# State update of linear attention: one matmul for each pair of heads, or one for each head in alternate column halves

## What was changed

Each pair's 128x128 matmul becomes two, one for each head: the 64 columns of decayed k of one head are stationary, its own 64 columns of v are moving, and the result goes to the head's 64 partitions. The heads of a pair lie in the two column halves of the array in turn. The blocks off the diagonal are no longer written. The semaphore rises twice for each update, and the two engines that wait for it count so.

```diff
                 if u >= 2:
-                    pool.wait_ge(s["update_ps"], u - 1)
+                    pool.wait_ge(s["update_ps"], 2 * (u - 1))
...
-                dve.wait_ge(s["update_ps"], u + 1)
+                dve.wait_ge(s["update_ps"], 2 * (u + 1))
...
                 for pair in range(HP):
-                    c = slice(pair * P, (pair + 1) * P)
-                    mm = pe.matmul(psU[:, c], lhsT=kdec[u % 2][:, c], rhs=kv_sb[t % RING][:, 1, c], start=True, stop=True)
-                mm.then_inc(s["update_ps"], 1)
+                    for a in range(2):
+                        c = slice(pair * P + a * DH, pair * P + (a + 1) * DH)
+                        mm = pe.matmul(psU[DH * a:DH * (a + 1), c], lhsT=kdec[u % 2][:, c], rhs=kv_sb[t % RING][:, 1, c],
+                                       start=True, stop=True)
+                        if pair == HP - 1:
+                            mm.then_inc(s["update_ps"], 1)
```

## The computation

```python
def _attn_ref(q, k, v, lam):
    ...
    kv_state = np.zeros((B, H, D, D), dtype=np.float32)
    for b in range(nb):
        sl = slice(b * block, (b + 1) * block)
        qb, kb, vb = (q[:, :, sl], k[:, :, sl], v[:, :, sl])
        intra = np.einsum('bhic,bhjc->bhij', qb, kb) * Dmask[None]
        intra = np.einsum('bhij,bhjd->bhid', intra, vb)
        inter = np.einsum('bhid,bhde->bhie', qb * lam_pow[None], kv_state)
        out[:, :, sl] = intra + inter
        kb_dec = kb * rev_pow[None]
        kv_state = lam_block[None, :, None, None] * kv_state + np.einsum('bhsd,bhse->bhde', kb_dec, vb)
    return out
```

## Where the time went without the edit

| | |
|---|---|
| time, median of 3 (lowest to highest) | 467.52 us (466.86 to 469.54) |
| profiled execution: its time, its span | 468.0 us, 466.2 us |
| its mean granted TensorE clock | 0.977 of full speed |
| busy: TensorE, weight load, VectorE, ScalarE, GpSimd | 95%, 86%, 57%, 42%, 20% |
| chain that ended last: TensorE, DMA, VectorE | 90%, 4%, 2% |

### One profiled run, no edit

How to read it: one execution, slowest core, us unless ns; L and a number is a source line. 1 busy time by engine, 2 the same in 40 slices (tenths; PEclk the granted TensorE clock), 3 DMA queues, 4 the chain that set the end, 5 groups by cost and what they waited for, 6 DMA issues and landing times.

```text
span 466.2 us, 8128 instructions
## 1 busy us (share of the span) xinstructions
PE 443.0 (95%) x2877; PEld 398.9 (86%) x2878; DVE 265.7 (57%) x423; ACT 193.7 (42%) x306; POOL 94.7 (20%) x104
## 2 busy tenths in 40 slices
PE   8999995799999999999999992999999999999997
PEld 7898894698989898989898981998899889889985
DVE  6886967562929292929292925975344345525401
ACT  1244330245454545454545433876336244633400
POOL 5257632401414141414141410000000000000000
PEclk9999999789999999999999996899999999999999
DMA  8999951280747565746567405300000010000001
GB/s 302 403 408 376 350 218 46 69 287 33 264 188 257 195 247 206 259 191 257 193 240 299 157 22 177 117 0 17 30 25 0 22 45 0 12 33 22 0 24 45
DMA packets 27416, 70.35 MB, mean 151 GB/s; under 512 B 3136, under 2 KB 3136, under 8 KB 27392
## 3 DMA queue, kind: packets, MB, share of 16 engines
q1 hardware_dynamic: 22416, 57.68, 33.6%
q0 software_dynamic: 2816, 9.18, 5.3%
q10 hardware_dynamic: 2160, 3.18, 1.8%
HBM read 59.27 MB, written 10.75 MB: 150 GB/s over the span
## 4 chain that ended last, share of the span: by engine, by line
PE 90%; DMA 4%; DVE 2%; POOL 1%; issue 1%; SPq 1%; ACT 0%; POOLq 0%; DVEq 0%
PE bank L1026 25%; PE bank L1028 25%; PE bank L1027 25%; PE bank L955 2%; PE bank L965 2%; PE bank L944 2%; PE bank L931 2%; PE bank L973 2%; DMA kv_sb<-in_kv_dram 2%; PE bank L1037 2%; PE bank L980 1%; PE bank L1096 1%; DMA keep<-y_dram 1%; POOL slot_col L410 1%; DMA x_tok<-x_dram,slots 1%
## 5 line engine op out<-in xcount | busy, mean ns | idle before, releaser
L1026 PE MATMUL bank<-xh,wh 128*128 128x256 f32 x256 | 73.2, 286 | 2.4 <-issue 2.4
L794 DVE TENSOR_TENSOR wl<-raw,wh 128x1024 fp32r<-128x1024 f32 x64 | 73.4, 1219 | 1.9 <-ACT wh L497 1.9
L1027 PE MATMUL bank<-xl,wh 128*128 128x256 f32 x256 | 73.2, 286 | 0.0
L1028 PE MATMUL bank<-xh,wl 128*128 128x256 f32 x256 | 73.2, 286 | 0.0
L497 ACT ACTIVATE wh<-raw 128x1024 fp32r<-128x1024 f32 x64 | 61.7, 1052 | 1.5 <-issue 1.5
L1026 PEld LDWEIGHTS bank<-xh,wh 128*128 128x128 f32 x256 | 49.9, 195 | 3.0 <-issue 2.7
L1026 PE MATMUL bank<-wh,hh 128*128 128x512 f32 x128 | 50.6, 396 | 0.0
L1027 PEld LDWEIGHTS bank<-xl,wh 128*128 128x128 f32 x256 | 49.8, 195 | 0.3
L1027 PE MATMUL bank<-wl,hh 128*128 128x512 f32 x128 | 49.9, 390 | 0.0
L1028 PE MATMUL bank<-wh,hl 128*128 128x512 f32 x128 | 49.9, 390 | 0.0
L1028 PEld LDWEIGHTS bank<-xh,wl 128*128 128x128 f32 x256 | 49.9, 195 | 0.0
(11 more groups left out here) (161 smaller groups left out, 840.6 us busy)
## 6 DMA issues: line engine op xcount, KB each, us to landing
raw<-in_w_dram SPq DMA_DIRECT2D x64, 512.0 KB, 6.6
qk_sb<-in_qk_dram SPq DMA_DIRECT2D x12, 512.0 KB, 7.8
kv_sb<-in_kv_dram SPq DMA_DIRECT2D x12, 512.0 KB, 6.9
x_dram<-keep ACTq DMA_DIRECT2D x12, 256.0 KB, 6.1
keep<-y_dram SPq DMA_DIRECT2D x12, 256.0 KB, 4.9
out_dram<-o_sb SPq DMA_DIRECT2D x12, 256.0 KB, 2.0
raw<-in_w_k_dram SPq DMA_DIRECT2D x4, 512.0 KB, 9.9
raw<-in_w_v_dram SPq DMA_DIRECT2D x4, 512.0 KB, 7.5
```

The costliest lines, as they stand in the source:

```text
L794: dve.tensor_tensor(parts[1 - p][1][:, c, :], raw[:, c, :], parts[1 - p][0][:, c, :].bitcast(F32), ALU.subtract).then_inc(s["part_l"], 1)
L1026: pe.matmul(ps, lhsT=a_high, rhs=b_high, start=start, stop=False)
L1027: pe.matmul(ps, lhsT=a_high, rhs=b_low, start=False, stop=False)
L1028: return pe.matmul(ps, lhsT=a_low, rhs=b_high, start=False, stop=stop)
```

## A guess before measuring

The prediction took TensorE, running without a gap in the attention's chunks, to bound the stage: an update of 0.89 us instead of 1.09 us saves 0.2 us, 2.0 us in ten, giving 465.5 us, between 463.8 and 467.7.

## Measured

The kernel now needs 1.2% less time.

The kernel takes 461.84 us, median of four (460.93 to 463.62), against 468.26 us for the kernel before in the same comparison: ratio 0.9879, 95% interval 0.9855 to 0.9904. The profiled execution has a span of 460.2 us against 466.2 us, at a mean granted clock of 0.981 against 0.977.

The account below looks back on a forecast made before the run.

Parts of the forecast that it names:

- That TensorE sets the pace there, and that the saving goes through: In the attention's chunks TensorE runs without a gap, so what each of ten updates saves shortens the stage.
- The price of the new update: In each chunk, sixteen half-size instructions were to take 0.89 us instead of 1.09 us, saving 0.2 us an update.
- two neighbouring rows: The values within the chunk (sixteen in 1.02 us) and the logits (eight in 0.79 us), taken to bound the new update.
- The floor of 0.79 us: If two half loads cost one full load, as in the logits at 99 ns, the update takes 0.79 us, saving 0.30 us.
- my upper bound: If the values' 64 ns come from issue or weight load, the new update takes 1.02 us and saves 0.07 us.
- VectorE as a limit: In a late chunk VectorE waits only 0.32 us for the scores; a saving beyond 0.3 us would become a wait for VectorE.
- The other side: Halves don't overlap, 99 ns an instruction: update 1.58 us, 0.49 us more, kernel about 472.4 us; slower by over 0.5%: chance 0.10.

Follow-up runs that it names:

- a second one: The changed kernel executed once more with no edit, beside the kernel before: 461.98 us against 467.91 us, ratio 0.9873.
- a third: The kernel before with 12 more idle transposes behind the first transposes of x, against the kernel before: 468.21 us, ratio 0.9994.

## Looking back

### Why the prediction was wrong

It said 465.5 us, between 463.8 and 467.7, from ten updates that save 0.2 us each. Measured were 461.84 us, 6.4 us less than the kernel before in the same comparison and 5.9 us less in a second one.

**Main cause of the outcome.** In each chunk with an update, update and values together take 1.49 us instead of 2.12 us, because the two heads of a pair now run side by side in the halves of the array: two matmul instructions of 64 stationary and 64 moving columns start 7 ns apart and the next two 58 ns after them, where one of 128 and 128 columns took 112 ns (0.43 us of the 0.62 us). Most of the rest, 0.14 us, is a pause ahead of the values that fell away. TensorE sets the pace there and, from 12 us on, waits only three times in the attention, 1.8 us in all, so the attention ends 4.8 us earlier (at 65.86 instead of 70.66 us). The form of the update is what does it: with the halves kept but 128 columns moving, update and values took 1.90 us and the kernel 465.14 us; with 64 columns moving but the whole array loaded, 2.95 us and 475.87 us; with the changed kernel's own instructions, the left half's first and then the right half's, 1.77 us and 465.47 us (six of its ten executions had a mean clock of 0.974 or less; the three at 0.981 took 462.53 us).

**That TensorE sets the pace there, and that the saving goes through: right.** The prediction let each update's saving shorten the attention in full. A chunk went from 5.58 to 4.96 us. The first update's saving was lost, because the second waited 1.1 us for VectorE's state and started when it did before (13.14 against 13.15 us); 0.4 us went to a wait for the decayed k and 0.3 us to one for the scaled q. Nine times 0.62 us less 0.7 us is 4.9 us, and 4.8 us was measured. That the second update started at the same time in both is in part luck of the two traces: in a third, with the attention of the kernel before unchanged, the second update started 0.6 us earlier and the attention ended at 70.07 us. So the 4.8 us hold to about 0.6 us.

**The price of the new update: the step that failed.** From two neighbouring rows I took the update to lie between 0.79 and 1.02 us and used 0.89 us. It takes 0.61 us. The floor of 0.79 us came from the gate logits, eight instructions with a full load and nine moving columns, 99 ns each: I took two half loads to cost as much as one full load. They don't. By the recorded starts an instruction with 128 stationary columns follows the one before it after 112 ns, whether 9, 64 or 128 columns move; the 99 ns was a mean over a row. With 64 stationary and 64 moving columns it follows the one before it in its half after 58 ns, and the other half does the same at the same time. With 64 stationary and 128 moving columns it is 109 ns. So two half loads cost half a full one where the moving columns are halved as well: 54 ns in each of eight, 0.43 us of the 0.62 us. The Trainium skill, page "TensorEngine Tiling (Array Packing)", section "Key Properties", says that different tiles can load weights and multiply in parallel. The starts agree: 7 ns between neighbours in different halves. So does the run with one half first: there the right half began 0.28 us later, and update and values took 0.28 us more.

**What was missing: the values.** The values within the chunk, the row behind the update, were not in the sum. They have the same instructions as before and went from 1.02 to 0.88 us, also where the update kept 128 moving columns. What had changed for them is what stands ahead of them: instructions of the whole array before, of column halves now. That is 0.14 us a chunk, 1.4 us in ten, and with 128 columns moving it is two thirds of what update and values gain. The starts show it as two pauses: before, 205 ns from the last update to the first values and 160 ns to the next of that half; now 58 and 112 ns. The remaining 0.05 us of the 0.62 us is gained at the first instructions of the update (213 ns from the first to the second before, 107 ns from the first to the second of a half now). The pauses also spoiled my upper bound: the 1.02 us of the values, which I read as the price of halves, held them. The same page and section say that a change of the tiling mode drains TensorE. The starts agree with that reading: scores in row halves, then the whole array, then column halves were two changes, and now there is one. What the engine does in such a pause no run here shows.

**VectorE as a limit: too strict.** I expected a saving beyond 0.3 us a chunk to turn into a wait for VectorE in the late chunks. The saving was 0.62 us, VectorE's waits for the scores fell from 6.3 to 3.5 us over the stage, and TensorE waited for VectorE twice, 1.1 us for the state at the second update and 0.3 us for the scaled q near the end of the stage. A small slack in one chunk was not a cap on the stage. GpSimd, of which I said only that it has more idle time, came as near: from 28.6 to 42.0 us the changed kernel's chain runs through its work and the waits between, and 0.4 us of it, for the decayed k, reached TensorE.

**The clock: not in the sum.** In the two traces the first unit of the experts differs by 1.49 us, since the granted clock fell to 0.50 in one of them; with the 4.8 us that makes the 6 us by which the spans differ. The trace of the run with the whole array loaded has that fall as well, and the other four have none. Shortening TensorE's stillness ahead of that unit from 2.45 to 1.08 us in the kernel before left the time as it was (ratio 0.9994). Among executions of like mean clock the gain is 4.1 us (at 0.981 or 0.982) and 5.4 us (at 0.978). So about 4 to 5 us are the matmuls', twice what was forecast and more, and the rest of the 6 us goes with the clock, as far as is known. Whether the change makes such falls rarer stays open.

**The other side.** The slower outcome, 472.4 us, supposed that halves don't overlap and each of sixteen instructions takes 99 ns. That, and more, is the price of sixteen instructions on the whole array (121 ns on average, slower by 8.2 us), not of halves.

### What to carry to other kernels

Where a product needs only the diagonal blocks of a 128-wide result, give each block its own column half and its own moving columns, with the halves in turn; the number of instructions says little, since twice as many cost 0.61 us here instead of 1.09 us. Price an instruction by both its numbers of columns, and from the starts of single instructions: a row's mean also holds what happens where the form of the matmuls changes (99, 121 and 136 ns here for one and the same pace of 112 ns). And look at the row behind the changed one: instructions that follow others of the same tiling got cheaper here without being touched.

### What the hardware showed that was not expected

- Matmul instructions of fp32 with 128 stationary columns started 112 ns apart with 9, 64 and 128 moving columns alike. With 64 stationary columns those of one half started 58 ns apart with 64 moving columns and 109 ns with 128, and the other half ran beside it.
- A matmul of one half is recorded as started ahead of earlier ones of the other half. In the run that gives the left half's instructions first, the last updates of the right half (L945) stand in the timeline (start us, us, what) behind the first values of the left half (L958), though the program has all of L945 first:

```profile
17.29 0.79 PE L945 MATMUL bank<-kv_sb,kdec 128*64 128x64 f32 x13
17.87 0.32 PE L958 MATMUL bank<-AT,kv_sb 128*64 128x128 f32 x1
17.92 0.28 PE L945 MATMUL bank<-kv_sb,kdec 128*64 128x64 f32 x2
18.03 0.27 PE L958 MATMUL bank<-AT,kv_sb 128*64 128x128 f32 x1
18.04 0.22 PE L945 MATMUL bank<-kv_sb,kdec 128*64 128x64 f32 x1
18.09 1.04 PE L958 MATMUL bank<-AT,kv_sb 128*64 128x128 f32 x14
```

The Trainium skill, page "TensorE: Matmul & The Clock Gate", section "The mechanism", says under "What overlaps and what doesn't" that matmuls start and end in program order. This trace shows starts out of order between column halves: values of the left half at 17.87 us, updates of the right half at 17.92 us.

- The same kernel on the same chip spread over 4.9 us (465.26 to 470.18 us in 25 executions), mostly with its mean granted clock, 0.970 to 0.982. All eight executions of the changed kernel (460.93 to 463.62 us) lie below these; the gains of about 2 us with 128 columns moving and with one half first are seen only in medians of several executions.
